# The 64-row remainder products of experts, gated layer and router logits taken over all 128 rows of the array

### What does this kernel compute?

```python
# 1. attention: 4 batches, 8 heads, 768 steps, head size 40, a gated recurrence
for t in range(S):
    C = f_stab * C + i_stab * outer(v[t], k[t]); n = f_stab * n + i_stab * k[t]
    y[t] = sigmoid(o_gate[t]) * (C @ q[t]) / max(abs(n @ q[t]), 1)
# 2. experts: x is y as (3072, 320); w1 (8, 320, 1024), w2 (8, 1024, 320)
logits = x @ w_gate
e = argmax(logits); gate_w = softmax(logits)[e]
eom = sigmoid(x @ w_output_gate)
out = gate_w * eom[e] * (relu(x @ w1[e]) @ w2[e])
# 3. gated layer: w_gate, w_val (320, 1536), w_out (1536, 320)
result = (sigmoid(x @ w_gate) * (x @ w_val)) @ w_out
```

### What was edited?

The three remainder products over 64 rows are taken over 128 rows. In experts and gated layer the further rows multiply the low part of one operand by the low part of the other. In the logits they multiply by rows of `wr` that a new memset on GpSimd sets to zero.

```diff
@@ gate_tables, gpsimd
             nc.gpsimd.memset(keep.zrow[:], 0.0).then_inc(pool_c, 1)
+            nc.gpsimd.memset(keep.wr[0:P - REM, KF, :], 0.0)
             nc.gpsimd.memset(keep.ident[:], 0.0).then_inc(pool_c, 1)
@@ attention, tensor, logits
                 for k in range(KF + 1):
-                    r0 = 0 if k < KF else P - REM
-                    last = nc.tensor.matmul(p_lg, xt[r0:P, k, :], keep.wr[r0:P, k, :], start=(k == 0), stop=(k == KF))
+                    last = nc.tensor.matmul(p_lg, xt[:, k, :], keep.wr[:, k, :], start=(k == 0), stop=(k == KF))
@@ experts, tensor, layer1
-                    nc.tensor.matmul(p_h[n][:], xl[0:REM, KF, :], wt[0:REM, bass.ds(at + (L1REM + n * HW), HW)],
+                    nc.tensor.matmul(p_h[n][:], xl[:, KF, :], wt[:, bass.ds(at + (L1REM + n * HW), HW)],
                                      start=False, stop=True).then_inc(l1_done, 1)
@@ gated, tensor, hidden
-                pairs += [(gh[:, KF, cols], xh[:, bass.ds(par, 1), KF, :]), (gh[0:REM, KF, cols], xl[0:REM, bass.ds(par, 1), KF, :])]
+                pairs += [(gh[:, KF, cols], xh[:, bass.ds(par, 1), KF, :]), (gh[:, KF, cols], xl[:, bass.ds(par, 1), KF, :])]
```

### What does the profiler show before the change?

The page is one execution under the profiler, slowest core; times in us unless marked ns, Lnnn a source line. Parts: engine busy times, 40 slices in busy tenths (PEclk is TensorE's granted clock), DMA queues, the critical chain, the costliest instruction groups (busy, mean ns, idle before and its releaser), DMA issues. The chain is left out here.

```text
span 1008.2 us, 16419 instructions
## 1 busy us (share of the span) xinstructions
PE 935.1 (93%) x4941; PEld 737.4 (73%) x4942; DVE 401.7 (40%) x769; ACT 282.0 (28%) x592; POOL 278.9 (28%) x279
## 2 busy tenths in 40 slices
PE   0999999846999999999995999999999999999998
PEld 0898888734788788777773777777777777777775
DVE  8388888961232222322335542222222222222221
ACT  3334444321222322222223332222222222222211
POOL 7134344652765666530005002002002002000000
PEclk9999999967999999999996999999999999999999
DMA  6445489238677888573102001001001001000000
GB/s 233 118 123 161 147 248 245 68 123 253 201 241 225 265 259 256 161 233 110 47 32 71 1 1 32 27 1 31 26 0 31 26 0 31 26 0 1 27 1 26
DMA packets 55170, 103.48 MB, mean 103 GB/s; under 512 B 5920, under 2 KB 41120, under 8 KB 54368
## 3 DMA queue, kind: packets, MB, share of 16 engines
q0 software_dynamic: 20080, 57.55, 18.9%
q1 hardware_dynamic: 30960, 38.01, 11.9%
q10 hardware_dynamic: 4096, 7.51, 2.5%
HBM read 86.53 MB, written 16.32 MB: 102 GB/s over the span
## 5 line engine op out<-in xcount | busy, mean ns | idle before, releaser
L1455 PE MATMUL p_v<-wt 128*128 (+1 forms) x576 | 164.4, 416 | 0.0
L1455 PE MATMUL p_g<-wt 128*128 (+1 forms) x576 | 160.1, 409 | 2.3 <-issue 2.3
L1417 DVE TENSOR_TENSOR gh<-p_v,sg 128x512 f32<-128x512 f32 x72 | 49.8, 691 | 265.5 <-PE p_v L1455 253.2
L1455 PEld LDWEIGHTS p_v<-wt 128*128 128x128 f32 x576 | 102.1, 187 | 57.3 <-issue 43.1
L1455 PEld LDWEIGHTS p_g<-wt 128*128 128x128 f32 x576 | 105.6, 189 | 44.6 <-issue 28.9
L130 POOL TENSOR_TENSOR wt<-raw,wt 128x2048 f32 (+5 forms) x26 | 101.3, 3904 | 66.8 <-DMA wt<-in_w 46.9
L1177 PE MATMUL ep_h<-wt,exh 128*128 x310 | 99.9, 420 | 2.0 <-DVE exl L1104 2.0
L1467 PE MATMUL p_o<-wt,ghh 128*128 128x320 f32 x288 | 96.1, 334 | 0.4 <-DVE ghl L1419 0.4
L1311 POOL DMA_INDIRECT yg<-ys_sorted,keep_pos x24 | 23.4, 973 | 259.8 <-PE gp_x L1444 252.9
L1363 ACT CAST ghh<-gh 128x512 fp32r<-128x512 f32 x72 | 44.6, 620 | 173.2 <-DVE gh L1417 173.2
L1360 ACT ACTIVATE sg<-p_g 128x512 f32<-128x512 f32 x72 | 43.1, 598 | 168.0 <-PE p_g L1455 168.0
(11 more groups left out here) (224 smaller groups left out, 1477.6 us busy)
## 6 DMA issues: line engine op xcount, KB each, us to landing
wt<-in_w POOLq DMA_DIRECT2D x8, 1280.0 KB
raw<-in_w POOLq DMA_DIRECT2D x7, 1280.0 KB, 15.9
wt<-in_w POOLq DMA_DIRECT2D x8, 1024.0 KB
raw<-in_w POOLq DMA_DIRECT2D x7, 1024.0 KB, 12.3
kv<-in_kv ACTq DMA_DIRECT2D x20, 320.0 KB, 3.1
xin<-xs_sorted SPq DMA_DIRECT2D x32, 192.0 KB, 4.8
ys_sorted<-ey SPq DMA_DIRECT2D x31, 192.0 KB, 1.9
ktk<-in_k SPq DMA_DIRECT2D x24, 180.0 KB
```

The lines of the kernel that those rows point to most:

```text
L1417: nc.vector.tensor_tensor(h[f % 2][:], p_v[:], sg[f % 2][:], ALU.mult).then_inc(h_done, 1)
L1455: last = nc.tensor.matmul(bank[:], w, x.rearrange("p u t -> p (u t)"), start=(i == 0), stop=(i == len(pairs) - 1))
```

### How fast was the old version?

| what | value |
| --- | --- |
| measured time, median of 3 | 1004.59 us |
| profiled execution, span | 1008.2 us |
| PE, PE weight load, busy in the span | 935.1 us (93%), 737.4 us (73%) |
| DVE, ACT, POOL busy in the span | 401.7, 282.0, 278.9 us |
| 40 to 175 us (attention), PE busy, granted clock | 133.78 of 135 us, 1.00 |
| 210 to 560 us (experts mostly), PE busy, granted clock | 311.18 of 350 us, 0.93 |
| 620 to 1008 us (gated layer), PE busy, DVE, ACT, granted clock | 383.38 of 388 us, 99.25, 84.65, 1.00 |
| longest waits of PE | 22.9 us for the first exponentials, 16.0 us for the first expert input, 10.3 us for the first scaled gated input |

### What was predicted before the run?

TensorE was taken to bound both stages where most of the change acts. Gains of 58 us (gated layer), 25 (experts) and some 2 (logits) gave 1004.6 - 85 = 920 us, 8 times in 10 between 908 and 940.

### Faster or slower?

New time over old: 0.9313, so faster.

The kernel after takes 936.9 us (median of 4 runs, 933.69 to 938.43) against 1004.89 us (4 runs, 1003.8 to 1006.42): ratio 0.9313, 95% interval 0.9285 to 0.934, a gain of 68 us.

A forecast was written before the change was run, and what follows sets the result against it.

The forecast's parts named there:

- The direction and the cause: Gated layer, experts and logits: 64-row products break the overlap of weight loads with products; 920 us, faster 0.96.
- The change of height, not the product: Gated layer: load gaps of 0.35 and 0.25 us put down to the change of array rows, not to the bank.
- The rates in the gated layer: Gated layer: 16 hidden products at 0.228 us take 3.65 of 4.45 us; 0.80 us lost per unit, 58 us for 72.
- The experts: Expert stage: 62 remainder products of the same shape as the gated layer's, 0.40 us each, 25 us.
- little turning into new waits: Hidden bank to output product: the chain has over 5 us, so little of the gain becomes a new wait.
- The logits: Logits stage, which VectorE also fills: 25 small remainder products give some 2 us.
- all of it lies on TensorE's order: Gated layer, experts and logits: the whole 85 us gain lies on TensorE's order, which sets the end.
- The way to the other side: Last 450 us: gaps stay, coming from each sum's end, and clock falls from 1.00 to 0.93; 1038 us, slower 0.02.

### Why was the prediction right, and where its size was off?

**The direction and the cause: right.** The forecast was that the kernel gets much faster because 64-row products break the overlap of weight loads with products. This is the main cause, and it is shown: the loads sat idle 0.35 us before and 0.25 us after each 64-row load, those stretches are gone, and a unit of the gated layer (two banks of eight products, twelve output products) went from 6.20 to 5.42 us with the same columns and the same number of products. With the gated layer alone changed the kernel took 950.85 us against 1005.1, 54.3 of the 68 us.

**The change of height, not the product: right.** The forecast put the gap down to a change of array rows. With the two 64-row products of a unit put side by side and none of them widened, the kernel took 980.32 us: the second one's weights loaded 0.11 us behind the first's, and a unit took 5.85 us. A product over 96 rows cost what one over 128 costs (952.44 us). So the stall belongs to the step between a 64-row product and its taller neighbours, and not to the small product, to the end of a bank's sum or to a number of rows that differs. The weight loads sit idle 0.36 us before such a product and 0.25 us behind it, or 0.36 us on each side of a pair. The Trainium skill, TensorEngine Tiling (Array Packing), Key Properties, states that "Changing tiling mode (not just tile) drains the TensorE". The runs agree in that the loads stop at a change of height and not between neighbours of one height. A change there and back costs 0.43 us here between 512-column products, and 0.39 us where a unit has two of them.

**The rates in the gated layer: right.** The forecast took 0.228 us for an undisturbed product of 512 columns and so 0.80 us for a unit, 58 us for 72 units. Measured were 0.229 us, 0.78 us and 55.2 us.

**The experts: the mechanism right, the size wrong.** The forecast gave 0.40 us for each of 62 products, 25 us. In an undisturbed stretch a token tile got shorter by 0.73 us, 22.6 us for 31 tiles; the stretch gained 13.2 us, or 10.5 against the shortest of four profiles of the old expert code. So the mis-sized step was to take all of it as time on TensorE's order, with little turning into new waits. The kernel before had no wait there for the experts' weights, and none was reckoned for a faster TensorE. After the change TensorE waited 5.5 us in four places for GpSimd to finish the low parts of the weights, and 1.8 us more than before for a token tile's input. On top of that the granted clock, at its full 2.4 GHz level all through this stretch in the profile before, was at 1.2 GHz for a while behind the longest wait of each kind (a mean of 0.72 of full speed from 374 to 380 us, 0.50 from 453 to 457).

With GpSimd working out only a quarter of the columns of those low parts for the last five experts, the wait fell to 1.2 us, both low stretches of the clock were gone, and the kernel took 930.69 us. The experts then gained 20.0 of the 22.6 us, and 2.4 us of the rest are a longer wait for input. That shows that the preparation of weights now limits this stretch, by some 6 us. The low clock behind the wait for GpSimd disappeared together with that wait. The one near 455 us need not come from the change: one also stood, at a mean of 0.75, behind an input wait of 1.7 us in a run that left the experts unchanged, and none stood behind an input wait of 2.8 us in the run with the lighter preparation. What brings it is left open, and so is the cause of the input wait.

**The logits: not shown as time.** 2 us were forecast for 25 small remainders. The products did get closer: in undisturbed stretches one token tile's logits followed the last one's by 6.72 us before and by 6.51 us after (6.72 also with the gated layer alone changed), so a 64-row remainder between 16-column products cost about 0.2 us, though no idle time of the weight loads is listed beside it. But the stretch as a whole didn't get shorter by it: from the first to the last logits it took 170.5 us before, 169.7 with the gated layer alone changed, and 171.7 after. TensorE's order does not set the length of this stage throughout, so the forecast's step "all of it lies on TensorE's order" doesn't hold here either. The first expert product came at 236.1 us before and at 233.2 us after, and at 231.2 to 239.3 us in runs that left the logits unchanged.

**The way to the other side.** It was that the gaps stay and that fuller rows bring the granted clock of the gated layer down to 0.93, 1038 us. Neither happened: the clock stayed at 1.00 from 560 us to 880 us.

Sum: 55.2 + 13.2 + 2.9 + 0.1 = 71.4 us in the profiled executions, against 85 forecast. Of the 13.6 us that are missing, 11.8 lie in the experts, 2.8 in the gated layer, and 1.0 came the other way. The medians differ by 68 us only, about what the gated layer and the experts give together (68.4); the 2.9 us of the start are within what one and the same code varies there.

### What carries over to other kernels?

In a run of full-height products, don't take a remainder over 64 rows: fill the rows with zeros or with something harmless that is in place already, or put such products side by side so that they share one change. Between 512-column products the cost is read from idle time of the weight loads before and behind the product with nothing to wait for, not from the product's own duration; between the 16-column products of the logits it shows only in the distance between starts. When an engine gets faster in a stage with a second pipeline beside it (here weights prepared by GpSimd), compare that pipeline's pace too, even if it shows no wait yet.

### What was not expected?

- 96 rows cost what 128 do, 5.46 and 5.42 us for a unit, while 64 rows cost 6.20. The same was to be seen in the trace of before: the 66-row weight loads of attention stand right behind 128-row loads without a gap.

Timeline of weight loads in attention, kernel before (start, length, engine, line, names, array):

```profile
103.43 0.18 PEld L821 LDWEIGHTS p_d<-mask,identb 128*128 128x128 bf16 x1
103.54 0.20 PEld L822 LDWEIGHTS p_d<-gb,src_now 66*128 66x128 f32 x1
103.72 0.37 PEld L825 LDWEIGHTS p_s<-qd,ktk 120*128 120x128 f32 x2
```

- Two neighbouring 64-row products of different banks overlap their weight loads, 0.11 us apart.
- A change there and back costs a little more when it is the only one: 0.43 us for one in a unit, 0.39 for each of two. The run with one had an added instruction on TensorE's queue, which may have a part in it.
- Waits of 1.7, 2.0 and 3.1 us in a stage that is otherwise full were followed by stretches at 1.2 GHz, the first of them with the experts' code unchanged; one of 2.8 us, in the run with the lighter preparation, was not.
